# Attention and two feed-forward layers: the first batch and the first block in another order, keys one slot earlier, the gate's square on ACT

**Trace summary.** One profiled execution on the slowest core, in us unless ns is written; L12 is line 12 of the kernel. 1 busy time (PEld: TensorE's weight loads), 2 busy tenths in 40 slices (PEclk: granted clock), 3 DMA queues, 4 the chain that ended last, 5 costly groups with the idle time before them and its releaser, 6 DMA issues.

```text
span 1772.5 us, 20991 instructions
## 1 busy us (share of the span) xinstructions
PE 1690.7 (95%) x7568; PEld 1364.2 (77%) x7568; DVE 791.7 (45%) x1060; ACT 424.9 (24%) x712; POOL 546.6 (31%) x410
## 2 busy tenths in 40 slices
PE   5666899999999999999999999999999999999998
PEld 4455677777777777778888788888888888888887
DVE  3666685867667585865367412121211212121211
ACT  3222212212121212211123423222222222222222
POOL 4532253444435253442222222222222222222222
PEclk9888999999999999999999999999999999999999
DMA  5435344443525244441023301010101010101000
GB/s 137 98 77 135 108 103 115 93 107 78 128 66 121 85 103 114 88 112 59 0 66 99 121 0 48 1 47 0 47 0 47 0 47 3 45 12 35 17 6 24
DMA packets 139797, 114.96 MB, mean 65 GB/s; under 512 B 86676, under 2 KB 95892, under 8 KB 139764
## 3 DMA queue, kind: packets, MB, share of 16 engines
q1 hardware_dynamic: 139764, 114.53, 24.0%
HBM read 74.65 MB, written 39.85 MB: 65 GB/s over the span
## 4 chain that ended last, share of the span: by engine, by line
PE 86%; DVE 8%; DMA 3%; issue 2%; ACT 2%; SPq 0%; DVEq 0%; ACTq 0%
PE ps_y L585 14%; PE ps_y L586 14%; PE ps_y L587 14%; PE ps_h L585 14%; PE ps_h L587 13%; PE ps_h L586 13%; PE ps_a L555 1%; PE ps_a L526 1%; DVE g_tmp L968 1%; DVE g_tmp L966 1%; DVE g_tmp L971 1%; DVE prob L914 1%; DVE wout_lo L886 1%; DVE row_sum L907 1%; DMA y_dram<-y_sb 1%
## 5 line engine op out<-in xcount | busy, mean ns | idle before, releaser
L1047 POOL TENSOR_TENSOR g_lo<-g_tmp,g_hi 128x512 fp32r<-128x512 f32 x288 | 376.0, 1306 | 1146.9 <-ACT g_hi L790 1146.9
L585 PE MATMUL ps_h<-x_hi,win_hi 128*128 128x512 f32 x1144 | 454.7, 397 | 23.5 <-DVE x_lo L956 11.7
L587 PE MATMUL ps_h<-x_hi,win_lo 128*128 128x512 f32 x1144 | 448.4, 392 | 0.0
L586 PE MATMUL ps_h<-x_lo,win_hi 128*128 128x512 f32 x1144 | 448.3, 392 | 0.0
L975 DVE TENSOR_TENSOR g_tmp<-g_tmp,ps_h 128x512 f32<-128x512 f32 x144 | 99.1, 688 | 586.3 <-ACT g_tmp L786 586.3
L790 ACT ACTIVATE g_hi<-g_tmp 128x512 fp32r<-128x512 f32 x288 | 182.0, 632 | 641.3 <-DVE g_tmp L971 521.0
L585 PEld LDWEIGHTS ps_h<-x_hi,win_hi 128*128 128x128 f32 x1144 | 216.6, 189 | 87.0 <-issue 29.7
L587 PEld LDWEIGHTS ps_h<-x_hi,win_lo 128*128 128x128 f32 x1144 | 216.6, 189 | 45.9
L586 PEld LDWEIGHTS ps_h<-x_lo,win_hi 128*128 128x128 f32 x1144 | 216.8, 190 | 43.3
L585 PE MATMUL ps_y<-g_hi,wout_hi 128*128 128x512 f32 x576 | 229.1, 398 | 8.5 <-DVE g_tmp L971 7.2
L586 PE MATMUL ps_y<-g_lo,wout_hi 128*128 128x512 f32 x576 | 225.1, 391 | 0.0
(11 more groups left out here) (86 smaller groups left out, 1220.0 us busy)
## 6 DMA issues: line engine op xcount, KB each, us to landing
p_dram<-x_raw SPq DMA_DIRECT2D x28, 384.0 KB, 2.4
kv_raw<-in_k_dram SPq DMA_DIRECT2D x16, 576.0 KB
y_dram<-y_sb SPq DMA_DIRECT2D x36, 256.0 KB, 2.0
x_raw<-y_dram SPq DMA_DIRECT2D x18, 512.0 KB, 4.5
out_dram<-y_sb SPq DMA_DIRECT2D x36, 256.0 KB, 2.0
kv_raw<-in_v_dram SPq DMA_DIRECT2D x15, 576.0 KB
x_raw<-x_dram SPq DMA_DIRECT2D x16, 512.0 KB, 4.0
w_raw<-in_moe_w_in_dram SPq DMA_DIRECT2D x30, 256.0 KB, 3.8
```

Of the source, the lines that this page charges most:

```text
L585: mm(dst, w_h, a_h, start=first, stop=False)
L586: mm(dst, w_h, a_l, start=False, stop=False)
L587: return mm(dst, w_l, a_h, start=False, stop=last)
L1047: nc.gpsimd.tensor_tensor(g_lo[:, s % G_BUFS, :], g_tmp[:, s % T_BUFS, :], g_hi[:, s % G_BUFS, :].bitcast(F32), ALU.subtract).then_inc(g_l ...
```

**Starting point.**

| | us, or share |
|---|---|
| median of three runs | 1774.62 |
| the profiled execution, its own time | 1774.56 |
| its span | 1772.5 |
| PE busy | 1690.7 (95%) |
| DVE, ACT, POOL busy | 791.7, 424.9, 546.6 |
| granted clock, steady blocks | 1.00 |
| granted clock over the whole span | 0.985 |

**Task.**

```
scores = q @ k_p.T / 8;  attn = exp(scores - max) / (sum + 1e-9);  x = attn @ v_p     # (4608, 512)
h = x @ w_in1      # (512, 2048)
y = gate(h) @ w_out1    # gate: h where h >= 1, 0 where h <= -1, else (h+1)^2/4
h2 = y @ w_in2;  out = (h2 * sigmoid(h2)) @ w_out2
```

**Change tried.** In the first batch each unit's keys, queries and values get PSUM banks of their own (`early_kT`, `early_qT`, `early_o`) and each unit's queries a place of their own (`early_q`), so that the loads of SP need no wait. PE's order is new: scores run two units ahead, and the hidden pass of unit c-1 comes behind the values of c. DVE pools a third key pair, POOL one.

The ring has seven places first, then five, then three (`LANDS`). Pieces 0 to 11 are started by SP, 12 to 31 by ACT: after the high split of n it starts n+3. 9 pieces are split ahead of block 0; pieces 9, 10 and 11 are split in its steps 0, 1 and 2. `FIRST_SLOTS` is one step later for the first slots, and K is in slot 2.

The gate of layer 1 is split in two halves: DVE clamps h to -1..1, ACT squares t+1 (`gate_begin`), and DVE finishes (`gate_end`). On DVE and ACT the attention of the slot before now stands between the halves. On ACT K, V and S all stand in their slot's own place.

The diff below has, in this order, the tables and tiles, the loads that SP starts (`attention_dmas` is as before without its weights), PE's order in the first batch, ACT's part and DVE's.

```diff
-RING = 5
+RING = 7
-PIECES = {3: [("Q", 0), ("K", 0)]}
+PIECES = {2: [("K", 0)], 3: [("Q", 0)]}
-FIRST_SLOTS = [[0], [1], [], [2, 3], [4], [5, 6, 7, 8]]
+FIRST_SLOTS = [[], [0], [1], [2], [3, 4], [5, 6, 7, 8]]
+        early_q = [q_pair[:, 0, :], q_pair[:, 1, :], x_raw[:, 2, :], x_raw[:, 3, :]]
+        early_kT = [ps_y[:, 2, c * keys:(c + 1) * keys] for c in range(PAIRS)]
+        early_qT = [ps_a[:, 1, :], ps_h[:, 1, :], ps_y[:, 3, :], ps_h[:, 0, :]]
+        early_o = [ps_h[:, 1, :], ps_a[:, 0, :], ps_y[:, 0, :], ps_y[:, 1, :]]
+        LANDS = list(range(RING)) + [n % (RING - 2) for n in range(20)]
+        LANDS += [n % W_BUFS for n in range(2 * W_PIECES - len(LANDS))]
...
-        FIRST_LOADS = 12
+        FIRST_LOADS = 9
+            if s < 3:
+                return [FIRST_LOADS + s]
+            at = FIRST_LOADS + 3 + 2 * (s - 3)
+        def next_load(n):
+            return {27: -1, 28: 30, 29: 31, 30: -1, 31: -1}.get(n, n + 3)
...
+            load_early(2, 0)
             load_early(0, 1)
-            load_early(2, 0)
-            load_weight(0)
-            sp.wait_ge(qT_made, 1)
             load_early_q(2)
+            load_early(3, 0)
             load_early(1, 1)
-            load_early(3, 0)
-            load_weight(1)
+            load_weight(sp, 0)
+            load_early_q(3)
             load_early(2, 1)
-            load_weight(2)
-            sp.wait_ge(qT_made, 2)
-            load_early_q(3)
+            load_weight(sp, 1)
             load_early(3, 1)
...
+            load_q_tail(0)
+            sp.wait_ge(qT_made, 3)
+            load_weight(sp, 5)
+            sp.wait_ge(qT_made, 4)
+            load_weight(sp, 6)
             load_kv(k, 1, 0)
-            load_q_tail(0)
-            first_weights(5, 9)
-            sp.wait_ge(qT_made, 3)
             load_q(1, 0)
-            first_weights(9, 12)
+            for n in range(7, FIRST_LOADS + 3):
+                load_weight(sp, n)
+            load_q(1, 1)
...
-            first_keys(0)
-            first_queries(0)
-            first_scores(0)
+            for c in range(2):
+                first_keys(c)
+                first_queries(c)
+                first_scores(c)
             for c in range(PAIRS):
-                if c + 1 < PAIRS:
-                    first_keys(c + 1)
-                    first_queries(c + 1)
-                    first_scores(c + 1)
                 first_probs(c)
+                if c + 2 < PAIRS:
+                    first_keys(c + 2)
+                    first_queries(c + 2)
                 first_values(c)
-                first_hidden(c)
+                if c + 2 < PAIRS:
+                    first_scores(c + 2)
+                if c >= 1:
+                    first_hidden(c - 1)
+            first_hidden(PAIRS - 1)
...
+                else:
+                    act.wait_ge(ramp_done, B * FC + (s + 1))
+                    nc.scalar.activation(t, t, ACT.Square, bias=1.0).then_inc(square_done, 1)
...
                     before, behind = slots_of(B, s)
+                    gate_begin(B, s, layer)
                     for slot in before:
-                        attention_slot(B, slot, units, "KV")
+                        attention_slot(B, slot, units)
-                    gate_high(B, s, layer)
+                    gate_high(B, s)
-                    for slot in before:
-                        attention_slot(B, slot, units, "S")
                     for n in loads(s):
                         split_high(n)
+                        if first and next_load(n) >= 0:
+                            load_weight(act, next_load(n))
...
+                nc.vector.tensor_scalar(t, bank_of(B, s), -1.0, 1.0, ALU.max, ALU.min
+                                        ).then_inc(ramp_done, 1)
+            def gate_end(B, s, layer):
-                    nc.vector.tensor_scalar(t, h, 1.0, 1.0, ALU.min, ALU.add).then_inc(ramp_done, 1)
-                    nc.vector.scalar_tensor_tensor(out=t, in0=t, scalar=0.0, in1=t, op0=ALU.max,
-                                                   op1=ALU.mult).then_inc(square_done, 1)
...
-                    gate(B, s, layer)
+                    if layer == 0:
+                        gate_begin(B, s)
+                    for slot in before:
+                        attention_slot(B, slot, units)
+                    gate_end(B, s, layer)
```

More of the change, by code:

```diff
@@ L166, in build @@
         kv_added = sem("kv_added")
+        early_q_landed = [sem(f"early_q_landed{c}") for c in range(PAIRS)]
         q_landed = [sem("q_landed_even"), sem("q_landed_odd")]
@@ L214, in w_dst @@
             return w[:, c, col:col + BLOCK]
+        LANDS = list(range(RING)) + [n % (RING - 2) for n in range(20)]
+        LANDS += [n % W_BUFS for n in range(2 * W_PIECES - len(LANDS))]
         def ring_place(n):
-            slot, turn, before = (n % RING, n // RING, n - RING) if n < 2 * RING else \
-                ((n - 2 * RING) % W_BUFS, 2 + (n - 2 * RING) // W_BUFS,
-                 n - RING if n < 2 * RING + W_BUFS else n - W_BUFS)
+            same = [m for m in range(n) if LANDS[m] == LANDS[n]]
+            slot = LANDS[n]
             place = w_raw[:, slot, :] if slot < W_BUFS else x_raw[:, slot - W_BUFS, :]
-            return place, w_landed[slot], 16 * (turn + 1), before
+            return place, w_landed[slot], 16 * (len(same) + 1), same[-1] if same else -1
         def wait_split(eng, n):
@@ L228, in wait_split, with load_weight @@
                 eng.wait_ge(w_lo_done, n - POOL_PIECES + 1)
+        def load_weight(eng, n):
+            layer, i = piece_of(n)
+            is_in, c, col = w_piece(i)
+            w = ((w_in1, w_out1), (w_in2, w_out2))[layer][0 if is_in else 1]
+            place, landed, _, before = ring_place(n)
+            if before >= 0:
+                wait_split(eng, before)
+            eng.dma_start(place, w[c * P:(c + 1) * P, col:col + BLOCK]).then_inc(landed, 16)
         def load_of(layer, i):
             return PLACE[i] if layer == 0 else W_PIECES + i
[L233 removed]
+        FIRST_LOADS = 9
         def rest_loads(s):
[L236 to L237 removed]
+            if s < 3:
+                return [FIRST_LOADS + s]
+            at = FIRST_LOADS + 3 + 2 * (s - 3)
+            return range(at, min(at + 2, W_PIECES))
+        def next_load(n):
+            return {27: -1, 28: 30, 29: 31, 30: -1, 31: -1}.get(n, n + 3)
         SWAP_TAIL = 2 * (FC - 4)
@@ L369, in load_x, with attention_dmas @@
                              .rearrange("c p t -> p c t")).then_inc(x_landed[half], 16)
-            def attention_dmas(b, after, weights=lambda i, j: None):
+            def attention_dmas(b, after):
                 n = b + 1
@@ L515, in turn_keys @@
                 last.then_inc(kT_made, 1)
[L517 to L521, removed]
             def pair_scores(banks, c):
@@ L662, in first_keys @@
                 pe.wait_ge(early_added[2 * c], 3)
-                if c >= 2:
-                    pe.wait_ge(x_lo_done, c - 1)
-                transpose_keys(ps_a[:, 0, 0:keys], c).then_inc(kT_made, 1)
+                transpose_keys(early_kT[c], c).then_inc(kT_made, 1)
             def first_queries(c):
-                pe.wait_ge(q_landed[c % 2], 32 * (c // 2 + 1))
-                if c >= 2:
-                    pe.wait_ge(pT_copied, c - 1)
-                turn_pair(c % 2)
+                pe.wait_ge(early_q_landed[c], 32)
+                for t in range(TILES):
+                    cols = slice(t * P, (t + 1) * P)
+                    last = nc.tensor.transpose(early_qT[c][:, cols], early_q[c][:, cols], ident[:])
+                last.then_inc(qT_made, 1)
             def first_scores(c):
@@ L766, in _, with attention_slot @@
             task_of = {"K": copy_keys, "S": exponential, "V": copy_output}
-            def attention_slot(b, slot, most, kinds):
+            def attention_slot(b, slot, most):
                 for kind, u in PIECES.get(slot, ()):
-                    if kind in kinds and u < most and not (kind == "K" and most == 1):
+                    if kind in task_of and u < most and not (kind == "K" and most == 1):
                         task_of[kind](b, u)
@@ L865, in _ @@
             first_input(3)
-            for n in range(7, FIRST_LOADS):
-                split_high(n)
-            one_block(0, 0, UNITS, loads=rest_loads)
+            split_high(7)
+            split_high(8)
+            one_block(0, 0, UNITS, loads=rest_loads, first=True)
             with act.Fori(1, batches - 1) as b:
@@ L990, in one_block @@
                 for s in range(FC):
-                    gate(B, s, layer)
                     before, behind = slots_of(B, s)
-                    for slot in before + behind:
+                    if layer == 0:
+                        gate_begin(B, s)
+                    for slot in before:
+                        attention_slot(B, slot, units)
+                    gate_end(B, s, layer)
+                    for slot in behind:
```

(4 more changed lines are left out.)

132 lines of the change are left out of this document (59 added, 73 removed).

**Estimate beforehand.** PE was taken as the bound, idle early because block 0's weight loads stood behind semaphores. First batch -13, rest of block 0 -33 and steady blocks -7.8 made -54 from 1774.6, so 1721 us; range 1702 to 1744.

**Effect.** Run time went down by 2.8%.

The changed kernel takes 1726.47 us (median of four, 1724.96 to 1727.4) beside 1774.81 us for the kernel before (four, 1773.8 to 1775.92): ratio 0.9724, 95% interval 0.9709 to 0.974. It is 48 us faster; 54 were forecast (1721), and the time lies in the range.

The account below looks back on a forecast made before the run.

Parts of the forecast that it names:

- A dispatch bound, not bandwidth: Block 0: weight loads stand behind SyncE's semaphore waits; 113 GB/s at DMA share 0.44, against 254 GB/s at 10 to 20 us.
- The first batch: Start to last first hidden pass: three units of 8.5 us after x_lo at 22.5, ending at 52 instead of 65.2; -13.
- 7.2 to 10: First batch: us per unit, summed from PE's operations in order and a hidden pass; 8.5 was taken.
- my lower bound of 47: First batch: earliest end of the last hidden pass, in us, at 7.2 us a unit.
- The rest of block 0: After the first batch: floor 88, start 9, clock 3, weight waits 5, so 105 us instead of 138; -33.
- splits 2.5: Block 0's start: splits of pieces 9, 10 and 11, 0.83 us each, within 15.5 us until the four gates are done.
- The steady blocks: Six blocks: PE's waits for copied keys (5.9 us) and maxima (1.9) go; -7.8.
- all behind it on DVE moves up 1.0 us: Steady blocks: maxima at 309.4 instead of 310.42 move later DVE work forward, so queries and keys are ready before 318.17.
- A: Rival, block 0: paced by its loads, ten steps at 2 us more, 1741 us, at the extreme 1754; chance 0.18.
- B: Rival, ACT: Square and Exp share no table, two reloads of 1.28 us a unit, 1740 us; chance 0.10.
- C: Rival: better than forecast, first two stages 49 + 93 us, no weight waits, start stall halved, 1706 or below; chance 0.14.
- D: Rival, layer 1: square stands behind ACT's attention-output copy, which waits for a store, delaying the gate; 1781 us; chance 0.04.

Follow-up runs that it names:

- y2_both: Changed kernel with, in block 0, low splits of pieces 10 and 11 behind gate 3 and the step-3 key copy behind high splits 12 and 13: 1713.85 us.
- y4_all: Changed kernel with both block 0 edits of y2_both and, in block 8's last step, ACT's high copy ahead of the next input's split: 1713.08 us.
- y1_splits_late: Changed kernel with, in block 0, low splits of pieces 10 and 11 behind gate 3 and high splits of 9 to 11 ahead of the gates: 1714.28 us.
- keys_slot_3: Changed kernel with the key task back in slot 3 everywhere: 1724.23 us, ratio 0.9714 to the kernel before.
- u6_gate_whole: Changed kernel with the whole gate on DVE, attention work and ACT's exponential behind it, keys in slot 2: 1728.42 us.
- square_on_dve: Changed kernel with the gate's square back on DVE, attention work still between the gate's halves: 1748.08 us, ratio 0.9839 to the kernel before.

**Why the prediction was right, and where its terms were off.**

**The bound.** "A dispatch bound, not bandwidth" is shown: with the loads back on SP block 0 loses 27.4 us at a lower rate. That is more than the whole 24.2 gained there: without this part the others leave block 0 3.3 us longer than before (144.3 for 141.0, S0 to S0).

**The first batch: -13 forecast, -19.9 measured.** The mechanism was right and the unit was mis-sized. The first x_lo was given as 22.5 and came at 22.24; the others (timeline):
```profile
27.19 0.69 DVE L974 TENSOR_TENSOR x_lo<-ps_a,x_hi 128x512 fp32r<-128x512 f32 x1
36.32 0.68 DVE L974 TENSOR_TENSOR x_lo<-ps_y,x_hi 128x512 fp32r<-128x512 f32 x1
40.38 0.69 DVE L974 TENSOR_TENSOR x_lo<-ps_y,x_hi 128x512 fp32r<-128x512 f32 x1 [3.39 <-ACT x_hi L855]
```
Three intervals took 18.1 us, not 3*8.5 = 25.5. I had counted a hidden pass and a unit's keys, queries and scores in each interval. In the new order the three together hold only two passes (0 and 1), the scores of two units (2 and 3) and the queries of one (3; those of unit 2 come ahead of values 0). With the prediction's own durations that is 3*(1.04+1.12+1.08) + 2*(1.25+2.7) + 0.6 = 18.2. A unit's terms as listed add up to 7.8 us (10.5 with the pass at the low clock), not to "7.2 to 10": so of the 7.4 us of miss 5.2 are the wrong count, and 2.1 what I had added for a low clock that stayed at 1.00. The last pass then ends at 45.3, 4.9 us after x_lo, where I had 4. Even my lower bound of 47 (by its terms 50) was too late.

**The rest of block 0: -33 forecast, -24.2 measured.** The failed step is the start. I had the four gates done at 15.5 us with "splits 2.5": 0.83 us each, the mean of the earlier trace rows. Two of them took 2.33 and 2.14 us beside POOL's work on SBUF (the third 0.64), and two waits for ACT's high part, of 1.22 and 1.27 us, came where I had one of 1.4. Gate 3 ended 18.7 us after S0, and PE waited 11.6 us for gates where I had 9 idle. The clock then stayed low for longer than the 7 us that I gave it (0.92 in 45 to 56, 0.58 in 56 to 70 us, 0.94 in 70 to 100). And I missed that with keys in slot 2 ACT waits 6.1 us for them with two splits behind it. The stage that the 105 stands for, from S0 to block 1's first hidden chunk, in the changed kernel:
```profile
45.30:159.30 114.00, 94.97 (x413) 73.17 (x413) 75.76 (x98) 40.59 (x71) 47.56 (x33) 0.91 0.51 135
```
PE's busy time is 6.7 us over the floor of 88.3, where I had 3 for the clock, and 19.0 us are idle where I had 9 + 5: 11.6 for gates, 2.7 for queries and 2.4 for turned probabilities, both of which I had at nothing, and 1.8 for split pieces, where my 5 us of waits on weights were too many. With both causes taken away the same stage takes 101.3 us in `y2_both` and 102.8 in `y4_all`, somewhat less than forecast. `y1_splits_late` alone has 103.3, so the start is most of it.

**The steady blocks: -7.8 forecast, -4.5 measured.** The wait on keys went, by the slot (shown by `keys_slot_3`), as the earlier trace rows let expect. But the queries were not in time "at 317.4, before 318.17": PE waits about 0.25 us in five blocks. The step that failed is "all behind it on DVE moves up 1.0 us". In the steady block from 262.9:
```profile
267.03 1.30 POOL L1070 TENSOR_TENSOR g_lo<-g_tmp,g_hi 128x512 fp32r<-128x512 f32 x1 [10.45 <-ACT g_hi L801]
267.22 1.13 DVE L927 TENSOR_SCALAR row_den<-row_sum 64x8 f32<-64x8 f32 x1
...
272.25 0.70 DVE L949 STREAM_TRANSPOSE qT<-q_pair 128x512 f32<-128x512 f32 x1
...
273.08 1.24 PE L529 MATMUL ps_a<-kT,qT 128*128 128x144 f32 x8 [0.25 <-DVE qT L949]
```
The small row_den operation now begins beside POOL's low copy and ends with it (268.35 and 268.33). DVE came to it 0.9 us earlier after S0 than before and lost 1.0 us in it, so the transpose starts 9.33 us after S0, as before (9.35). Over the steady blocks its mean, before and then after (groups by line; busy, mean ns, idle before):
```profile
L909 DVE TENSOR_SCALAR row_den<-row_sum 128x8 f32<-128x8 f32 (+1 forms) x30 | 22.7, 756 | 1.0
```
```profile
L927 DVE TENSOR_SCALAR row_den<-row_sum 128x8 f32<-128x8 f32 (+1 forms) x30 | 35.1, 1170 | 1.0
```
Steady periods fell by 0.71 us (99.77 to 99.06): the 1 us of key wait less the 0.25. By stretches that is 4.8 us up to block 7's S0 and 0.7 in layer 2, less 1.0 from block 7's S0 to the first sigmoid (180.2 for 179.2), with PE's wait of 1.8 us for POOL at 931 us. This last I can't lay to the change: PE waits 1.3 us there in the kernel before as well, and all ten other versions have 177.9 to 178.6 us.

Two runs together say which part earned it. With the gate in halves and the keys in slot 3 (`keys_slot_3`) the period is 99.76 us, as before. With the gate whole and slot 2 (`u6_gate_whole`) it is 99.1 in three of five blocks. So the slot did it, and the earlier maxima, on which the forecast also built, did not.

The ends of both operations agree with the Trainium skill, SBUF — State Buffer, section Who interferes with whom: VectorE and GpSimd share one port pair, whole instruction by whole instruction, an operation with two SBUF inputs or a tensor_scalar in a two-port mode among them. I had not used it; by it the 2.33, 2.14 and 1.13 us here and the 2.70 of the square alike are waits for POOL's instruction to end. That is read from starts and ends; no run here takes POOL's work away, but where `u6_gate_whole` starts row_den at 270.36, behind POOL's low copy (268.13 and 1.29 long), it takes 0.17.

**The rivals.** A (loads pace block 0): 1.8 us of waits for split pieces in PE. Its sign did come, and was a bad one: DVE waits 19.0 us in eight times for ACT's wout_hi from 45 to 162 us, 10.0 of them in one piece. But ACT never waits there for a weight to land; the 10 us are its wait for keys. B (table reloads): two table loads in all, as before, with 144 squares between exponentials and copies. The prediction had leaned on the Trainium skill, ScalarE: Activation LUTs, section Table sets, where square is not named beside copy; the trace decides that it rides along. (Two reloads of 2.66 us a unit would have made 1754 by the prediction's own terms, not 1750.) C: its first stage came (45), its second didn't, until y2. D (ACT's copy holds the square): PE is busy 99.75 of 100 us in a steady block, so no. But its neighbour is real: `square_on_dve` shows that a late gate delays that copy, the store behind it, and the load of probabilities, at 1.6 to 4.0 us a steady block.

**Open.** How much of the first batch's gain is the banks and how much the order, since the order needs the banks; what makes gate and input late in turn at block 8; and whether the two waits of block 0 are one or two.

**What to carry to other kernels.**

Put transfers whose time depends on one engine on a queue that waits for that engine anyway; a load behind another chain's semaphore costs that chain's lateness. When a pipeline fills, count per interval which stages really lie in it, and don't put work for later (splits, key copies) between the operations that the first consumer waits for: 11 to 13 us of 117 lay there. When an operation is moved, look what the partner of its memory port does at the new time, since its duration from the old place no longer holds.

**What was not expected of the hardware.**

A 64x8 tensor_scalar on VectorE takes 1.13 us where it takes 0.16 in the kernel before, and operations with two SBUF inputs of 128x512 2.1 to 2.7 us where others of the same form take 0.7, while GpSimd's operations run beside them. Square alternates on ScalarE with exponential and copy without a table load. PE's wait of 7.09 us at block 0's start ended at 57.89, and the 14 us from 56 on had a mean clock of 0.58; where PE had no such pause (y1), the same 14 us had 1.00.
